# Keys in chunks of 128, five early weight splits by GpSimd, and q's parts copied to the other 64 partitions by a transfer

## The diff under test

Keys are cut into three chunks of 128 and one of 64. In the 36 later heads the low part of the last chunk's probabilities goes into the free partitions of `prob_hi`'s tile, against a second copy of the 64 rows of v, so one matmul takes both parts. Both parts of q stand in one tile `q_pair`; for the heads after `n == H` their second copy is made by a transfer that ScalarE issues instead of by an instruction of ScalarE and one of VectorE. GpSimd splits chunks 7, 11, 15, 19 and 3 as well during the first batch; the four of them named in `EARLY` are stored at once and fetched back in the first feed-forward. The diff, cut:

```diff
+FULL = S // P
+REST = S - FULL * P
...
+EARLY = (7, 11, 15, 19)
+SPLIT = list(range(LEAD)) + list(EARLY) + [w for w in range(LEAD, KF + 2 * CO) if w not in EARLY]
...
-        k_stack = [sb(f"k_stack{i}", [P, S], F32R) for i in range(2)]
-        q_his = [sb(f"q_his{i}", [P, S], F32R) for i in range(2)]
-        q_los = [sb(f"q_los{i}", [P, S], F32R) for i in range(2)]
-        prob_hi = [sb(f"prob_hi{u}", [T, 2, S], F32R) for u in range(2)]
-        prob_lo = [sb(f"prob_lo{u}", [T, 2, S], F32R) for u in range(2)]
-        v_pair = [sb(f"v_pair{i}", [T, NT, 2, D], F32R) for i in range(2)]
+        k_stack = [sb(f"k_stack{i}", [P, NT * P], F32R) for i in range(2)]
+        q_pair = [sb(f"q_pair{i}", [P, 2, S], F32R) for i in range(2)]
+        prob_hi = [sb(f"prob_hi{u}", [P, 2, S], F32R) for u in range(2)]
+        prob_lo = [sb(f"prob_lo{u}", [P, 2 - u, S], F32R) for u in range(2)]
+        v_pair = [sb(f"v_pair{i}", [P, NT, 2, D], F32R) for i in range(2)]
         sum_hi = sb("sum_hi", [P, S], F32R)
         sum_lo = sb("sum_lo", [P, S], F32R)
         ones_block = sb("ones_block", [P, P], F32R)
         ident = sb("ident", [P, P])
         qk_nat = [sb(f"qk_nat{i}", [P, BLK + BLOCKS * D]) for i in range(2)]
-        v_nat = [sb(f"v_nat{i}", [T, NT, P]) for i in range(2)]
-        prob = [sb(f"prob{u}", [T, 2, S]) for u in range(2)]
+        v_nat = [sb(f"v_nat{i}", [P, NT, P]) for i in range(2)]
+        prob = [sb(f"prob{u}", [P, 2, S]) for u in range(2)]
...
+        q_his = [q_pair[i][:, 0, :] for i in range(2)]
+        q_los = [q_pair[i][:, 1, :] for i in range(2)]
...
+        def place(w):
+            return SPLIT.index(w)
+        def stores_before(w):
+            return len([x for x in SPLIT[:place(w)] if x % RING == w % RING])
+        def by_pool(w):
+            return place(w) <= LEAD + len(EARLY)
         def w_cols(w):
             return (KI if w < KF else HALF) * P
         def w_raw_view(w):
-            return w_raw[w % RAW][:, 0:w_cols(w)]
+            return w_raw[place(w) % RAW][:, 0:w_cols(w)]
...
             def load_v(n):
...
-                sp.dma_start(v_nat[i][:, :, v_cols(i)], v_t[b, s]).then_inc(v_loaded[i], 16)
+                whole, rest = v[b, s, 0:FULL * P, :].rearrange("(c p) d -> p c d", p=P), v[b, s, FULL * P:S, :]
+                sp.dma_start(v_nat[i][:, 0:FULL, v_cols(i)], whole).then_inc(v_loaded[i], 16)
+                sp.dma_start(v_nat[i][0:REST, FULL, v_cols(i)], rest).then_inc(v_loaded[i], 16)
+                if n >= H:
+                    sp.dma_start(v_nat[i][REST:P, FULL, v_cols(i)], rest).then_inc(v_loaded[i], 16)
             def load_raw(w):
-                wait(sp, w_lo_ready, w - RAW + 1)
-                buf = w_raw[w % RAW]
+                i = place(w)
+                wait(sp, w_lo_ready, i - RAW + 1)
+                buf = w_raw[i % RAW]
...
             def fetch_split(m, w):
...
+                if m == 0:
+                    sp.wait_ge(w_stored[w % RING], 16 * (len(EARLY) + 1))
...
             def weights(m, item):
...
-                if m == 0:
-                    if c + LEAD + RAW < CHUNKS:
-                        load_raw(c + LEAD + RAW)
-                    if c + LEAD < CHUNKS:
+                if m == 0 and c + LEAD < CHUNKS:
+                    if c + LEAD in EARLY:
+                        fetch_split(0, c + LEAD)
+                    else:
+                        if place(c + LEAD) + RAW < CHUNKS:
+                            load_raw(SPLIT[place(c + LEAD) + RAW])
...
-                    for w in range(RAW, LEAD):
-                        load_raw(w)
-                if 6 <= s < 6 + LEAD:
-                    store_split(s - 6)
-                if s == H - 2:
-                    for w in range(LEAD, LEAD + RAW):
-                        load_raw(w)
+                    load_raw(SPLIT[2])
+                if s in (2, 3, 4, 6, 8, 10):
+                    load_raw(SPLIT[(2, 3, 4, 6, 8, 10).index(s) + 3])
+                if s in (5, 7, 9):
+                    store_split(SPLIT[(s - 5) // 2])
+                if s in (4, 6, 8, 10):
+                    store_split(EARLY[s // 2 - 2])
...
             def scores(m):
...
+                    elif n == H:
+                        pe.wait_ge(q_hi_ready, n + 1)
                     else:
-                        pe.wait_ge(q_hi_ready, n + 1)
+                        pe.wait_ge(q_copied[i], 16 * ((n - H + 1) // 2))
                 wait(pe, tanh_ready, m - 1 if m <= FIRST else m)
                 for j in range(2):
                     c = 2 * u + j
-                    nc.tensor.matmul(s_out[0:T, j, 0:S], k_stack[i][:, c * T:(c + 1) * T], q_his[i][:, :],
+                    nc.tensor.matmul(s_out[:, j, 0:S], k_stack[i][:, c * P:(c + 1) * P], q_his[i][:, :],
                                      start=True, stop=False)
                 if u == 0:
                     pe.wait_ge(q_lo_ready, n + 1)
                 for j in range(2):
                     c = 2 * u + j
-                    last = nc.tensor.matmul(s_out[0:T, j, 0:S], k_stack[i][:, c * T:(c + 1) * T], q_los[i][:, :],
+                    last = nc.tensor.matmul(s_out[:, j, 0:S], k_stack[i][:, c * P:(c + 1) * P], q_los[i][:, :],
...
             def prob_v(m):
...
-                for j in range(2):
+                for j in range(2 - u):
                     nc.tensor.matmul(o_ps[i][:, 0:S], both[2 * u + j], prob_hi[u][:, j, :],
                                      start=u == 0 and j == 0, stop=False)
                 pe.wait_ge(prob_lo_ready, m - FIRST + 1)
-                for j in range(2):
+                for j in range(2 - u):
                     last = nc.tensor.matmul(o_ps[i][:, 0:S], both[2 * u + j], prob_lo[u][:, j, :],
-                                            start=False, stop=u == 1 and j == 1)
+                                            start=False, stop=False)
+                if u == 1:
+                    last = nc.tensor.matmul(o_ps[i][:, 0:S], both[FULL], prob_hi[1][:, 1, :], start=False, stop=True)
...
             def split_qk(n):
...
-                nc.scalar.copy(keys_in_order(n, k_stack[i][D:P, :]), keys_of(n, turned[D:P, 0:S])).then_inc(k_hi_ready, 1)
+                nc.scalar.copy(keys_in_order(n, k_stack[i][D:P, 0:S]), keys_of(n, turned[D:P, 0:S])).then_inc(k_hi_ready, 1)
                 last = nc.scalar.copy(q_his[i][0:D, :], turned[0:D, 0:S])
-                if n >= H:
+                if n == H:
                     last = nc.scalar.copy(q_his[i][D:P, :], turned[0:D, 0:S])
                 last.then_inc(q_hi_ready, 1)
+            def copy_q(n):
+                act.wait_ge(q_lo_ready, n + 1)
+                act.dma_start(q_pair[n % 2][D:P, :, :].bitcast(F32),
+                               q_pair[n % 2][0:D, :, :].bitcast(F32)).then_inc(q_copied[n % 2], 16)
...
+                    if n + 1 < TOTAL:
+                        copy_q(n + 1)
...
             def split_qk(n):
...
-                nc.vector.tensor_sub(keys_in_order(n, k_stack[i][0:D, :]), keys_of(n, turned[D:P, 0:S]),
-                                     keys_in_order(n, k_stack[i][D:P, :]).bitcast(F32)).then_inc(k_lo_ready, 1)
+                nc.vector.tensor_sub(keys_in_order(n, k_stack[i][0:D, 0:S]), keys_of(n, turned[D:P, 0:S]),
+                                     keys_in_order(n, k_stack[i][D:P, 0:S]).bitcast(F32)).then_inc(k_lo_ready, 1)
                 dve.wait_ge(q_hi_ready, n + 1)
-                for rows in (slice(0, D), slice(D, P)):
+                for rows in (slice(0, D), slice(D, P)) if n <= H else (slice(0, D),):
...
             def low_prob(m):
...
-                nc.vector.tensor_sub(prob_lo[u][:, :, :], prob[u][:, :, :],
-                                     prob_hi[u][:, :, :].bitcast(F32)).then_inc(prob_lo_ready, 1)
+                last = nc.vector.tensor_sub(prob_lo[u][:, :, :], prob[u][:, 0:2 - u, :], prob_hi[u][:, 0:2 - u, :].bitcast(F32))
+                if u == 1:
+                    last = nc.vector.tensor_sub(prob_hi[1][REST:P, 1, :], prob[1][0:REST, 1, :],
+                                                prob_hi[1][0:REST, 1, :].bitcast(F32))
+                last.then_inc(prob_lo_ready, 1)
...
             def sum_chunks(m):
...
-                    nc.vector.tensor_add(sums[0:T, :], prob[0][:, 0, :], prob[0][:, 1, :]).then_inc(sums_ready, 1)
+                    nc.vector.tensor_add(sums[:, :], prob[0][:, 0, :], prob[0][:, 1, :]).then_inc(sums_ready, 1)
                 else:
-                    for j in range(2):
+                    for j, rows in enumerate((slice(0, P), slice(0, REST))):
                         dve.wait_ge(sums_ready, 3 * (n - H) + j + 1)
-                        nc.vector.tensor_add(sums[0:T, :], sums[0:T, :], prob[1][:, j, :]).then_inc(sums_ready, 1)
+                        nc.vector.tensor_add(sums[rows, :], sums[rows, :], prob[1][rows, j, :]).then_inc(sums_ready, 1)
...
-                nc.vector.memset(v_nat[i][:, :, side], 1.0).then_inc(ones_ready, 1)
```

(70 more changed lines are left out.)

## The program it belongs to

```python
# q, k, v: (4, 12, 448, 64); w_in (768, 2048); w_out (2048, 768); cap = 30
scores = 1 / np.sqrt(64) * np.matmul(q, k.transpose(0, 1, 3, 2))
scores = cap * np.tanh(scores / cap)
scores = scores - np.max(scores, axis=-1, keepdims=True)
attn = np.exp(scores)
attn = attn / (np.sum(attn, axis=-1, keepdims=True) + 1e-09)
x = np.matmul(attn, v)                   # heads side by side: x is (1792, 768)
h = x @ w_in
g = np.where(h > 0.0, h, np.exp(np.minimum(h, 0.0)) - 1.0)
out = g @ w_out
```

## Baseline

| | |
|---|---|
| time, median of 3 (lowest to highest) | 689.25 us (686.22 to 690.0) |
| profiled execution's own time, and its span | 688.34 us, 686.5 us |
| TensorE matmuls busy | 667.3 us (97%), 3223 instructions |
| VectorE busy | 545.6 us (79%) |
| ScalarE busy | 473.7 us (69%) |
| GpSimd busy | 65.5 us (10%) |
| granted TensorE clock | 1.00 in every stretch |
| matmuls started from 80 to 240 us | 765 |
| matmuls started from 240 to 400, and from 400 to 560 us | 792, 797 |

### Profiler output for the unedited kernel

One profiled execution on the slowest core, in us unless ns is written; L12 is line 12 of the kernel. 1 busy time (PEld: TensorE's weight loads), 2 busy tenths in 40 slices (PEclk: granted clock), 3 DMA queues, 4 the chain that ended last, 5 costly groups with the idle time before them and its releaser, 6 DMA issues.

```text
span 686.5 us, 9367 instructions
## 1 busy us (share of the span) xinstructions
PE 667.3 (97%) x3223; PEld 588.6 (86%) x3223; DVE 545.6 (79%) x876; ACT 473.7 (69%) x653; POOL 65.5 (10%) x99
## 2 busy tenths in 40 slices
PE   7999899999899999999999999999999999999997
PEld 5665798977889899999889999999999999999996
DVE  4898999999999999989899899999999885443000
ACT  6999699998988558888878657888888532331000
POOL 4423100011011000010111000001111100000000
PEclk9999999999999999999999999999999999999999
DMA  6355377787797759889766558889774527887663
GB/s 152 78 153 156 96 260 260 231 278 251 243 290 252 249 188 246 222 218 298 197 201 220 158 168 228 241 230 264 226 217 166 182 93 234 237 268 249 236 209 61
DMA packets 144575, 144.28 MB, mean 210 GB/s; under 512 B 93560, under 2 KB 118544, under 8 KB 138384
## 3 DMA queue, kind: packets, MB, share of 16 engines
q1 hardware_dynamic: 140368, 140.45, 68.2%
q0 software_dynamic: 2304, 2.89, 1.7%
q10 hardware_dynamic: 1856, 0.34, 0.3%
HBM read 112.90 MB, written 30.76 MB: 209 GB/s over the span
## 4 chain that ended last, share of the span: by engine, by line
PE 59%; issue 23%; DMA 9%; DVE 6%; ACT 2%; POOL 1%; SPq 0%; POOLq 0%; DVEq 0%; ACTq 0%
PE acc_ps L498 14%; PE acc_ps L499 14%; PE acc_ps L500 14%; PE o_ps L452 4%; DMA den_rows<-den_sb 4%; DMA recip_rows<-recip_compact 4%; PE s_ps L437 2%; PE s_ps L431 2%; PE o_ps L473 2%; PE o_ps L477 2%; DMA denom<-recip_rows 1%; POOL denom L1082 1%; DVE prob_lo L814 1%; DVE q_los L787 1%; DMA qk_nat<-in_k 1%
## 5 line engine op out<-in xcount | busy, mean ns | idle before, releaser
L498 PE MATMUL acc_ps<-x_hi,w_pair 128*128 128x448 f32 x379 | 139.4, 368 | 1.8 <-DVE e_sb L919 1.8
L498 PE MATMUL acc_ps<-g_hi,w_pair 128*128 128x448 f32 x384 | 140.7, 366 | 0.0
L499 PE MATMUL acc_ps<-g_lo,w_pair 128*128 128x448 f32 x384 | 140.5, 366 | 0.0
L500 PE MATMUL acc_ps<-g_hi,w_pair 128*128 128x448 f32 x384 | 140.2, 365 | 0.0
L499 PE MATMUL acc_ps<-x_lo,w_pair 128*128 128x448 f32 x379 | 138.7, 366 | 0.0
L500 PE MATMUL acc_ps<-x_hi,w_pair 128*128 128x448 f32 x379 | 138.5, 365 | 0.0
L661 ACT ACTIVATE prob<-s_ps,tanh_scale 112x896 f32<-112x896 f32 x78 | 78.3, 1004 | 22.8 <-PE s_ps L437 22.1
L664 ACT ACTIVATE prob<-prob,cap_sb 112x896 f32<-112x896 f32 x84 | 87.8, 1046 | 2.7
L717 ACT ACTIVATE e_sb<-acc_ps 128x448 f32<-128x448 f32 x64 | 34.6, 540 | 76.1 <-PE acc_ps L500 59.0
L814 DVE TENSOR_TENSOR prob_lo<-prob,prob_hi 112x896 fp32r<-112x896 f32 x72 | 78.0, 1084 | 1.6 <-ACT prob_hi L672 1.6
L498 PEld LDWEIGHTS acc_ps<-x_hi,w_pair 128*128 128x128 f32 x379 | 71.2, 188 | 9.3 <-DVE w_pair L939 2.9
(11 more groups left out here) (90 smaller groups left out, 1001.4 us busy)
## 6 DMA issues: line engine op xcount, KB each, us to landing
w_pair<-w_split SPq DMA_DIRECT2D x48, 768.0 KB, 5.5
w_pair<-w_split SPq DMA_DIRECT2D x36, 1024.0 KB, 5.3
w_split<-w_pair SPq DMA_DIRECT2D x16, 768.0 KB, 5.3
w_split<-w_pair SPq DMA_DIRECT2D x12, 1024.0 KB, 7.4
qk_nat<-in_q SPq DMA_DIRECT2D x72, 112.0 KB, 4.7
qk_nat<-in_k SPq DMA_DIRECT2D x70, 112.0 KB, 4.9
w_raw<-in_moe_w_in SPq DMA_DIRECT2D x16, 384.0 KB, 4.0
w_raw<-in_moe_w_out SPq DMA_DIRECT2D x12, 512.0 KB, 4.8
```

What stands on the lines that cost most here:

```text
L498: nc.tensor.matmul(acc[:, 0:S], wh, rows_hi(a), start=first and a == 0, stop=False)
L499: nc.tensor.matmul(acc[:, 0:S], wh, rows_lo(a), start=False, stop=False)
L500: last = nc.tensor.matmul(acc[:, 0:S], wl, rows_hi(a), start=False, stop=final and a == blocks[-1])
```

## Measured

Change in run time: +1.2%.

The changed kernel took 697.55 us (median of four executions; 693.88 to 703.01), the kernel before 689.62 us (with a fourth execution added to the three of the table above): a ratio of 1.0122, 95% interval 1.008 to 1.0164. It is 1.2% slower, which is clear of the noise, and the forecast was 677.5 us. The profiled execution took 699.96 us, its span is 698.1 us.

The account below looks back on a forecast made before the run. TensorE was taken to set the pace, with VectorE's queue limiting the first mixed stage and ScalarE the first stage. Gains of 7.2 + 5 - 0.5 = 11.7 us off 689.25 gave 677.5 us, range 669 to 687 us.

Parts of the forecast that it names:

- The transfer was put at nothing in the sum: Summing the terms: 7.2 + 5 - 0.5 = 11.7 us off, with no term for the q copy's transfer, 229 KB a head.
- TensorE sets the pace, so 36 fewer matmuls give 7.2 us: One of eight probability-times-value products removed in each of 36 heads, 0.201 us each; all should show where TensorE is full.
- VectorE's relief of about 9 us gives 5 us in the first mixed stage: From 80 to 240 us, dropped subtractions and weight splits relieve VectorE, clearing 5 of roughly 6 us of TensorE stalls.
- The rival: The q copy lands late or delays weight fetches; 36 heads wait about half a microsecond each, about 696 us; slower 0.09.
- The early splits cost the first stage 0 to 1 us: GpSimd's extra splits cost 1.815 us for the subtraction alone, but it has idle time: 0 to 1 us lost.

## Looking back

### Why the prediction was wrong

**The main cause.** The kernel became 1.2% slower because of the bytes of the new transfer, 224 KB in each of 35 heads. That the bytes cost it is shown by the runs that follow. The way by which they do is read from the traces: they delay small transfers that run at the same time, above all the round trip that carries the softmax sums out and their reciprocals back to VectorE, which is nearly full. With the transfer alone added to the old kernel it took 697.2 us (1.0097); with the rest of the change and no transfer 690.8 us (1.0002). The same bytes moved for nothing gave 1.0287 when ScalarE issued them and 1.0221 when SyncE did (two executions); the same issue with 3.5 KB gave 1.0001; and a third of the transfers, all in heads in which no reciprocal is on its way, cost nothing (0.9968, interval 0.994 to 0.9995). A round trip, from the issue of its first transfer to the landing of its last, took 23.4 us on average before, 25.4 us after, 27.3 us in the slowest run, and 23.3 to 23.6 us in the four runs that cost nothing (no transfer, a wait in ScalarE's queue in its place, 3.5 KB, a third of the transfers in quiet heads). VectorE's waits for it were 3.1 us before, 16.9 us after, 20.1 us in that slowest run, and 3.2 us or less in those four. The waits alone don't set the time, though: with the chunks of 128 alone, and no new transfer, one execution of 697.5 us had 8.6 us of them, and the median there is 692.9 us.

**The transfer was put at nothing in the sum.** This step failed, and it turned a tie into a loss. The 677.5 us hold no cost for moving q's second copy by a transfer, only a gain for the instructions that it replaces. Added alone to the old kernel it cost 0.97% net of that gain, about 7 us. The miss is 20 us in all: the change takes some 7 us more than the same kernel without the transfer, and the rest is the gain that didn't come.

**TensorE sets the pace, so 36 fewer matmuls give 7.2 us.** This step failed too. Without the transfer the kernel has the 36 fewer matmuls and the early splits, and ties. In its trace TensorE's idle stretches grew by 4.1 us and its clock cost 3.4 us, which eats the 7.2 us. The second and third mixed stages went from 160.7 and 158.2 to 159.1 and 157.4 us, 2.4 us of the 4.8 forecast for them, and the first from 174.4 to 175.5. A dense TensorE was taken to be the only limit, but VectorE was nearly as full, 18 to 19 us busy in most 20 us windows of the mixed stages. The chunks' second low-part instruction adds to it, and VectorE was busy 552.4 us with the chunks alone (692.9 us, 1.0036) against 545.6. So TensorE comes to the last head of a stage before VectorE is done and waits there: at 240 us, 3.1 us without the transfer where the kernel before waits 1.2 us. That VectorE holds back the gain is in part argued from these waits. The early splits took work off it with the chunks of 128 in place: VectorE was busy 164.8 us in the first mixed stage instead of 168.5, and the stage took 175.5 us instead of 177.1. No run took more.

**VectorE's relief of about 9 us gives 5 us in the first mixed stage.** The relief was sized right: VectorE was busy 157.2 us there after 166.3. The gain did not come (173.9 us after 174.4), but it held in kind. With the transfer alone VectorE did 7.6 us less there, and the stage took 170.7 us instead of 174.4, in spite of one wait of 3.6 us for the copy. What was missed is the other two mixed stages, 5.0 and 6.6 us longer.

**The rival: the copy lands late or delays weight fetches, about half a microsecond in each of 36 heads, 696 us, with a chance of 0.09 for slower.** The price was right (697.55), in part by luck, as the mechanism held only partly. Late landings are in the trace, but as six waits of 17.7 us together and not in every head, and no engine waited for weights. With nobody waiting for the landing the kernel still took 696.9 us (1.0084), so these waits mostly stand in for a delay that is there anyway. By the traces it is that of the reciprocals. The old trace showed how little room there was. First the reciprocals' arrival, then q's low part ahead of its scores:

```profile
200.16 0.63 DVE L894 TENSOR_TENSOR x_raw<-x_raw,denom 128x448 f32<-128x448 f32 x1 [0.36 <-DMA denom<-recip_rows]
...
341.43 0.62 DVE L894 TENSOR_TENSOR x_raw<-x_raw,denom 128x448 f32<-128x448 f32 x1 [1.80 <-DMA denom<-recip_rows]
...
344.67 1.25 DVE L787 TENSOR_TENSOR q_los<-t_ps,q_his 64x448 fp32r<-64x448 f32 x2
...
347.30 0.56 PE L431 MATMUL s_ps<-q_his,k_stack 128*112 128x448 f32 x2
```

VectorE already waited for the reciprocals four times, so there any added delay lengthens its wait. And q's low part was done at 345.92 for scores at 347.30, 1.4 us, where the page of the profile before gives 4.7 us as the median landing of a transfer of half the copy's size. That head became the longest wait of after.

**The transfers' delay.** The reciprocals' return, 112 KB, landed in 4.8 us at the median before and 5.9 us after. The Trainium skill's page "DMA: Bandwidth & Descriptors", section "Queues, rings and completion order", says that each DMA engine takes turns, a packet at a time, between the queues that have work for it. The trace agrees as far as it goes, though it doesn't show the turns: the copy has a queue of its own (q10 in the page of the profile), and most of the other landings grow with it.

**The clock.** The prediction left it out, as it stood at 1.00 in every window before. In the change it fell at four of the waits to 0.50 (1.2 GHz) for some microseconds each, 8.4 us in all, beside the 17.7 us of the waits themselves. Not all of this is due to the change: the trace of the kernel before was a fortunate one. In its 70 executions timed beside the experiments the mean clock was 0.991 to 1.000, in the middle 0.996, which is about 2.8 us of 690.

**The early splits cost the first stage 0 to 1 us.** It took 72.9 us after 72.1, and 71.9 to 74.2 us in the other runs with these splits: about right. What they brought later can't be told from noise: 1.0002 with them and without the transfer, 1.0036 with the chunks alone, with overlapping intervals.

**Open.** The unused transfer cost 2.9% when it did not wait for q's low part and 0.8% when it was issued behind it, with the same number of bytes. Its place relative to the round trip may decide, but the two runs also read different tiles, and where the worst place is wasn't measured. The quiet heads were tried with a third of the transfers only, and the same third in the other heads was not. It was also not tried to give the round trip more time and keep the whole transfer.

### What to carry to other kernels

A copy moved from a compute engine to a transfer is not free when the DMA engines are three quarters busy: find first which small transfer a full engine waits for, even for 0.4 us, since the new bytes are paid there. Before a product is taken off a full engine, look for the second full engine in the same windows; here TensorE and VectorE were both full, and the work taken from TensorE alone brought no time that can be told from noise. And for a copy that must land, subtract its landing from the shortest gap between producer and consumer in any head, not from the usual one.

### What the runs showed of the hardware that was not expected

TensorE's clock fell at short waits, but not at all of them. In the trace of the change each fall cost 1.7 or 3.4 us (half of the time at 0.50), and they came at idle stretches of 2.4, 2.7, 3.9 and 4.2 us. An idle stretch of 3.1 us that ended at 519 us had no fall at it, and neither had one of 2.5 us that ended at 173 us in the kernel before. With the transfer of 3.5 KB, two stretches of 2.5 us ended at 173 and 198 us, and the clock fell at the second alone.

The issue of the 224 KB transfer holds ScalarE's queue for 0.47 us, almost the 0.53 us of the copy instruction that it replaced. So ScalarE's queue was hardly relieved, though its busy time fell by 21 us.
